# Token tiles of an expert layer gathered by quarter rows and turned by VectorE's 32x32 transpose

**Profile.** One profiled execution on the slowest core, in us unless ns is written; L12 is line 12 of the kernel. 1 busy time (PEld: TensorE's weight loads), 2 busy tenths in 40 slices (PEclk: granted clock), 3 DMA queues, 4 the chain that ended last, 5 costly groups with the idle time before them and its releaser, 6 DMA issues.

```text
span 786.6 us, 18530 instructions
## 1 busy us (share of the span) xinstructions
PE 754.7 (96%) x6658; PEld 614.0 (78%) x6658; DVE 481.4 (61%) x1228; ACT 392.9 (50%) x844; POOL 382.7 (49%) x440
## 2 busy tenths in 40 slices
PE   4887999999999999999999999999999999999995
PEld 2435776776776765979998998998988988988984
DVE  6898898998998897976435344344344344353311
ACT  5997888888888887516233232232232242242200
POOL 0008999899899784045524414423413423423312
PEclk9998999999999999999999999999999999999998
DMA  7785443353353374229814804805715715613213
GB/s 164 215 232 157 115 135 108 105 163 107 105 166 104 92 221 149 64 38 302 270 52 81 267 5 79 267 14 77 257 20 81 246 22 101 225 36 57 42 22 46
DMA packets 51815, 98.49 MB, mean 125 GB/s; under 512 B 12832, under 2 KB 21792, under 8 KB 51744
## 3 DMA queue, kind: packets, MB, share of 16 engines
q1 hardware_dynamic: 40448, 74.55, 30.9%
q0 software_dynamic: 10720, 22.72, 15.3%
q10 hardware_dynamic: 576, 0.29, 0.2%
HBM read 66.38 MB, written 20.53 MB: 110 GB/s over the span
## 4 chain that ended last, share of the span: by engine, by line
PE 81%; DVE 4%; DMA 3%; issue 2%; ACT 1%; POOL 0%; POOLq 0%; DVEq 0%; ACTq 0%
PE ps L799 27%; PE po L816 24%; PE po L711 10%; PE ps L629 9%; PE pt L656 6%; DMA out_rows<-ys,iscat 2%; PE pt L635 2%; PE pt L670 1%; PE pt L643 1%; ACT work L1390 1%; DVE ohlo L1105 1%; DVE hT L1138 0%; DMA xg<-x_rows,rowi 0%; DMA xg<-x_rows,igath 0%; DVE wlo L1013 0%
## 5 line engine op out<-in xcount | busy, mean ns | idle before, releaser
L816 PE MATMUL po<-whi,hT 128*128 128x512 f32 (+1 forms) x640 | 161.2, 396 | 0.1
L799 PE MATMUL ps<-xT,whi 128*128 128x310 f32 (+1 forms) x960 | 159.9, 305 | 0.0
L1537 ACT ACTIVATE hT<-ps 128x310 fp32r<-128x310 f32 x112 | 48.2, 430 | 197.6 <-PE ps L799 197.6
L799 PEld LDWEIGHTS ps<-xT,whi 128*128 128x128 f32 x960 | 142.3, 189 | 0.8
L816 PEld LDWEIGHTS po<-whi,hT 128*128 128x128 f32 (+1 forms) x640 | 118.0, 188 | 25.8 <-DVE hT L1138 0.6
L1299 DVE SCALAR_TENSOR_TENSOR hT<-ps,hT 128x310 fp32r<-128x310 f32 x112 | 53.9, 481 | 133.1 <-ACT hT L1537 133.1
L1604 POOL TENSOR_SCALAR work<-work,rcp 128x576 f32<-128x576 f32 (+1 forms) x160 | 117.7, 745 | 20.5 <-DVE rcp L994 19.5
L1390 ACT ACTIVATE work<-ns,nmax 128x576 f32<-128x576 f32 (+1 forms) x160 | 123.1, 770 | 3.3 <-DVE nmax L981 3.1
L981 DVE CUSTOM_DVE_ANT_0 ns<-ps,slab 128x576 f32<-128x576 f32 (+1 forms) x160 | 119.8, 750 | 7.6 <-PE ps L629 5.9
L1646 POOL DMA_INDIRECT xg<-x_rows,igath x38 | 42.0, 1105 | 155.2 <-DVE ys L1314 73.7
L1659 POOL DMA_INDIRECT out_rows<-ys,iscat x35 | 60.2, 1720 | 96.7 <-DMA out_rows<-ys,iscat 66.6
(11 more groups left out here) (182 smaller groups left out, 1097.3 us busy)
## 6 DMA issues: line engine op xcount, KB each, us to landing
wraw<-in_mw SPq DMA_DIRECT2D x64, 512.0 KB, 10.5
slab<-work SPq DMA_DIRECT2D x33, 288.0 KB, 3.7
qraw<-in_qT SPq DMA_DIRECT2D x64, 144.0 KB, 2.8
vs<-in_v SPq DMA_DIRECT2D x32, 160.0 KB, 2.3
out_rows<-zeros SPq DMA_DIRECT2D x32, 152.0 KB
kraw<-in_kT SPq DMA_DIRECT2D x64, 72.0 KB, 2.4
x_rows<-xnat SPq DMA_DIRECT2D x8, 576.0 KB, 4.1
xg<-x_rows,igath POOLq DMA_INDIRECT x38, 3.7
```

The costliest lines, as they stand in the source:

```text
L799: mm = nc.tensor.matmul(ps[n % 4 // 2][:, n % 2, 0:w], w1s[i][pw][:, c, f * P:(f + 1) * P], x[px][:, c, :], start=j == 0 and c == 0, stop= ...
L816: mm = nc.tensor.matmul(po[0:m, (i + t) % 2, :], hT[px][:, at:at + m], w2s[i][pw][:, c, :], start=j == 0 and c == 0, stop=j == 2 and c == ...
```

**Timings so far.**

| what | value |
|---|---|
| median of 3 runs | 788.86 us (786.73 to 789.63) |
| profiled execution | 788.83 us, span 786.6 us |
| PE busy | 754.7 us, 96% of the span |
| DVE, ACT, POOL busy | 481.4, 392.9, 382.7 us |
| granted clock of TensorE over the span | 0.989 |
| chain of waits that ended last: PE | 81% of the span |
| first layer (L799) and second layer (L816) on the chain | 27% and 24% |
| DVE ys<-po (L1314), looped blocks | x35, 751 ns each |
| POOL xg<-x_rows,igath | x38, 1105 ns each |
| POOL out_rows<-ys,iscat | x35, 1720 ns each |

**Task.**

```python
attn = softmax(q @ k.T / 8 + bias)                  # B, H, S, D = 4, 8, 576, 64
x = (attn @ v).transpose(0, 2, 1, 3).reshape(N, DM)  # N, DM = 2304, 512
noisy = x @ w_gate + log1p(exp(x @ w_noise)) * noise
top2, top2_w = two largest of noisy, softmax of the two
out = zeros(N, DM)
for e in range(8):
    for k in range(2):
        mask = top2[:, k] == e
        h = maximum(x[mask] @ w1[e], 0.0)            # w1[e]: 512 x 1024
        out[mask] += top2_w[mask, k, None] * (h @ w2[e])  # w2[e]: 1024 x 512
```

**Change tried.** The columns of `x_rows` are stored permuted: feature q*128+m stands at place 4*m+q. From block 1's fourth tile on, a tile is gathered with four indirect DMAs instead of one, each fetching for every lane one quarter of a row (512 bytes): the lanes 32q to 32q+31 receive the q-th quarter of the rows, and gather number "band" serves tokens 31*band and on. One VectorE transpose over 32x32 squares then writes the turned tile to `xt` in SBUF, from where ScalarE and VectorE make the high and low parts as before. TensorE's transposes of these tiles are gone. The row numbers for the quarter gathers (`idx4`) are made once: 16 small TensorE products in block 0's first layer spread the list over the bands, and VectorE scales it. The order of GpSimd's work in block 0's tail is changed, and the weight load of block 1's first layer waits for the products. The tiles that TensorE still turns are read with a stride of four elements. (New semaphores and the declarations of unchanged shape are left out.)

```diff
...
     0, 128, 129, 257, 385, 513, 531, 532, 550, 694)
+QS = 4
+BAND = ROWS // QS
+SEG = DM // QS
+TLATE = {1: 3, 3: 4, 7: 0}
...
         keep = cst[:, C_KEEP:C_KEEP + NE * NT]
+        xt = cst[:, C_TRI:C_TRI + DM]
         rowi = sb("rowi", [P, NL + BT], U32)
+        steps32 = sb("steps32", [P, 5])
+        quart = steps32[:, 4:5]
+        idx4 = sb("idx4", [P, (NL + BT) * QS], U32)
         blocks = sb("blocks", [P, NBLK + 1], I32)
-        igath = [sb(f"igath{i}", [P, BT], U32) for i in range(2)]
+        igath = [sb(f"igath{i}", [P, BT * QS], U32) for i in range(2)]
         iscat = sb("iscat", [P, BT], U32)
...
             rsum = tmp("rsum", [P, NL])
-            rpad = tmp("rpad", [P, NL])
+            rpad = tmp("rpad", [P, NL + BT])
             tmp("above", [P, (nc.sbuf_top - 2 * WE * 4 + CD * F * 4 - nc.sbuf_base) // 4])
...
             group, c = divmod(u, NX)
-            dst = xnat[0:XT, :, group * 4 * D:(group + 1) * 4 * D].rearrange("p (a c) (h d) -> p c a h d", a=2, h=4)
-            return dst[:, c], bank[0:XT, :].rearrange("p (h a d) -> p a h d", h=4, a=2)
+            dst = xnat[0:XT, :, :].rearrange("p (a c) (m q) -> p c a q m", a=2, q=CD)
+            return dst[:, c, :, 2 * group:2 * group + 2, :], bank[0:XT, :].rearrange("p (a q m) -> p a q m", a=2, q=2)
...
             at = a * NX + cs[0]
-            return (xnat[0:XT, at:at + len(cs), g * 4 * D:(g + 1) * 4 * D],
-                    bank[0:XT, 0:len(cs) * 4 * D].rearrange("p (c e) -> p c e", c=len(cs)))
+            dst = xnat[0:XT, at:at + len(cs), :].rearrange("p c (m q) -> p c q m", q=CD)
+            return (dst[:, :, 2 * g:2 * g + 2, :],
+                    bank[0:XT, 0:len(cs) * 4 * D].rearrange("p (c q m) -> p c q m", c=len(cs), q=2))
...
             sp.wait_ge(routed_all, 1)
+            sp.wait_ge(bands_ready, 1)
             load_expert(1, second, range(W1C))
...
                 for j in range(4):
-                    mm = tr(bank[0:XT, j * P:(j + 1) * P], OT[:, group * 4 + j, c * XT:(c + 1) * XT], P)
+                    mm = tr(bank[0:XT, :].rearrange("p (a j d) -> p j a d", a=2, j=4)[:, j],
+                            OT[:, group * 4 + j, c * XT:(c + 1) * XT], P)
                 return mm
...
+            def chunk(t, c):
+                return xg[t][0:ROWS, :].rearrange("p (k c) -> p c k", c=CD)[:, c, :]
+
             def xtr0(t, dst):
...
                 for c in range(CD):
-                    mm = tr(dst[:, c * ROWS:(c + 1) * ROWS], xg[t][0:ROWS, c * P:(c + 1) * P], ROWS)
+                    mm = tr(dst[:, c * ROWS:(c + 1) * ROWS], chunk(t, c), ROWS)
                 mm.then_inc(xg_taken, 1)
...
                 for c in range(CD):
-                    mm = tr(pt[i][:, c * ROWS:(c + 1) * ROWS], xg[t][0:ROWS, c * P:(c + 1) * P], ROWS)
+                    mm = tr(pt[i][:, c * ROWS:(c + 1) * ROWS], chunk(t, c), ROWS)
                 mm.then_inc(xg_taken, 1)
...
                             first(i, f, n, j, px, pw, x, HB)
-                        if n in XLATE:
-                            xtr(b, XLATE[n], (i + XLATE[n]) % 2)
                 pe.wait_ge(w_split, (b + 1) * NC)
...
                     second(i, t)
-                    if not last and t < XB:
-                        xtr(b + 1, t, (i + 1 + t) % 2)
...
                     pe.wait_ge(routed_all, 1)
+                if n == CF + 1:
+                    pe.wait_ge(rows_ready, 1)
+                    pe.wait_ge(xlo_done, C_XLO + BT)
+                    for band in range(QS):
+                        for q in range(QS):
+                            mm = nc.tensor.matmul(pt[1][q * 32:(q + 1) * 32, band * NL:(band + 1) * NL],
+                                                  ident[:, band * BAND:band * BAND + 32], rpad[:, BT:NL + BT],
+                                                  start=True, stop=True)
+                    mm.then_inc(bands_ready, 1)
                 for j, (px, pw) in enumerate(PASSES):
...
                 pe.wait_ge(y_done, C_Y + t - 1)
+                if t == XB:
+                    pe.wait_ge(idx4_done, 1)
                 second(0, t, 2 * CF if t == XB else None, between=(lambda: xtr(1, 2, 1)) if t == BT - 1 else None)
...
-            def rows_of(acc, n, first, last):
+            def rows_of(acc, n, first, last, also=None):
                 some = slice(first, first + n)
...
                     after(V.tensor_tensor(rpad[:, some], acc[:, 0:n], rsum[:, some], ALU.add))
+                elif also is not None:
+                    V.tensor_tensor(rpad[:, some], acc[:, 0:n], rsum[:, some], ALU.add).then_inc(also, 1)
+                    V.tensor_tensor(rowi[:, some], acc[:, 0:n], rsum[:, some], ALU.add).then_inc(last, 1)
                 else:
...
             dve.wait_ge(listb_ready, 1)
-            rows_of(ps[1][:, 1, :], NLB, BT, routed_all)
-
+            after(V.memset(rpad[:, NL:NL + BT], float(N)))
+            rows_of(ps[1][:, 1, :], NLB, BT, routed_all, rows_ready)
+
+            def banded():
+                dve.wait_ge(bands_ready, 1)
+                dve.wait_ge(quart_done, 5)
+                V.tensor_scalar(idx4[:, BT * QS:].rearrange("p (t q) -> p q t", q=QS),
+                                pt[1][:, 0:QS * NL].rearrange("p (q t) -> p q t", q=QS),
+                                float(QS), quart, ALU.mult, ALU.add).then_inc(idx4_done, 1)
+
+            banded_cols = "p (i c s) -> p c i s"
+
+            def turned(g, t, loads):
+                dve.wait_ge(xlo_done, C_XLO + g)
+                dve.wait_ge(xg_loaded[t], loads)
+                V.transpose(xt.rearrange("p (b s) -> p b s", s=32), xg[t][:, :].rearrange("p (i r c) -> p i c r", i=QS, c=CD))\
+                    .then_inc(xg_taken, 1)
+
+            def xlow_of(g, t):
+                dve.wait_ge(xhi_done, g + 1)
+                cols = slice(t * ROWS, (t + 1) * ROWS)
+                V.tensor_tensor(xT[1][:, :, cols].rearrange("p c (i s) -> p c i s", i=QS),
+                                xt.rearrange(banded_cols, i=QS, c=CD)[:, :, :, 0:BAND],
+                                xT[0][:, :, cols].bitcast(F32).rearrange("p c (i s) -> p c i s", i=QS), ALU.subtract)\
+                    .then_inc(xlo_done, 1)
+
+            def loads_of(b, t):
+                return 16 * (2 + QS * (b - 1)) if t < XB else 16 * (1 + QS * b)
...
                     if n in XLATE:
-                        t = XLATE[n]
-                        xlow(BT * b + t, (i + t) % 2, t)
+                        xlow_of(BT * b + XLATE[n], XLATE[n])
+                    if n in TLATE and not (last and TLATE[n] < XB):
+                        t = TLATE[n]
+                        of = b if t >= XB else b + 1
+                        turned(BT * of + t, t, loads_of(of, t))
                 for t in range(BT):
                     g = BT * b + t
+                    if not last and 0 < t < XB:
+                        turned(g + BT, t, loads_of(b + 1, t))
                     if not last and 2 * t < NC:
...
                     if not last and t < XB:
-                        xlow(g + BT, (i + 1 + t) % 2, t)
+                        xlow_of(g + BT, t)
...
                 hlow0(n)
+                if n == CF + 1:
+                    banded()
                 if n % 2:
...
+            def xcopy_of(g, t):
+                act.wait_ge(xg_taken, g + 1)
+                nc.scalar.activation(xT[0][:, :, t * ROWS:(t + 1) * ROWS].rearrange("p c (i s) -> p c i s", i=QS),
+                                     xt.rearrange("p (i c s) -> p c i s", i=QS, c=CD)[:, :, :, 0:BAND],
+                                     ACT.Copy).then_inc(xhi_done, 1)
+
             def block_of(k, i, last):
...
                         t = XLATE[n - 1]
-                        xcopy(BT * b + t, (i + t) % 2, t)
+                        xcopy_of(BT * b + t, t)
                     act.wait_ge(h_ready, C_HALVES * b + n + 1)
...
                     if not last and t < XB:
-                        xcopy(BT * (b + 1) + t, (i + 1 + t) % 2, t)
+                        xcopy_of(BT * (b + 1) + t, t)
...
             pool.wait_ge(tri_loaded, 16)
+            for q in range(1, QS):
+                nc.gpsimd.tensor_scalar(steps32[:, q - 1:q], padc, N + q * (P // QS) + 0.5, 0.0, ALU.is_gt, ALU.add)\
+                    .then_inc(quart_done, 1)
+            pool.wait_ge(quart_done, 3)
+            nc.gpsimd.tensor_tensor(steps32[:, 3:4], steps32[:, 0:1], steps32[:, 1:2], ALU.add).then_inc(quart_done, 1)
+            pool.wait_ge(quart_done, 4)
+            nc.gpsimd.tensor_tensor(quart, steps32[:, 3:4], steps32[:, 2:3], ALU.add).then_inc(quart_done, 1)
...
+            xs4 = xs.rearrange("n (q c) -> (n q) c", q=QS)
+
+            def gather4(index, at, t):
+                for band in range(QS):
+                    nc.gpsimd.indirect_dma_start(out=xg[t][:, band * SEG:(band + 1) * SEG], out_offset=None, in_=xs4,
```

(32 more changed lines are left out.)

**Effect.** New time over old: 1.026, so slower.

The changed kernel takes 810.0 us (803.3 to 812.1, four runs) against 788.2 us (four runs): ratio 1.026, interval 1.020 to 1.033. It is 22 us slower, where 783.8 us, 5 us faster, was forecast. The execution that was profiled took 812.1 us, the slowest of the four; its span is 810.3 us against 786.6 us.

The account below looks back on a forecast made before the run. TensorE, never resting through the expert blocks, was taken as the bound: 788.9 - 13.4 (transposes) + 2.2 (index products) + 0.5 (quarter-row gathers) + 5 (stall) = 783.2, with strided reads 783.8 us; range 777.0 to 790.5.

Parts of the forecast that it names:

- The saving: Looped expert blocks: 32 tiles lose their TensorE transposes, 0.42 us each, taking 13.4 us off the chain.
- The step that failed: Later blocks: 20 gathers, five fetches and five scatters fill about 43 us of GpSimd in 55, so the backlog drains.
- The one-time stall: Block 1's second layer: third tile waits for the first one scaled, behind GpSimd's late row fetches; 5 us, once.
- The rival: Seven looped blocks: scatters queue behind gathers and landings, 2 us longer each, about 798 us; slower by over 0.5%: 0.11.
- strided reads: Reads of the permuted rows: a little extra, moving the forecast from 783.2 to 783.8 us.
- The index products: Block 0's first layer: 16 small TensorE products build the banded indices, with a short wait for the row list; 2.2 us.

**Why the prediction was wrong.**

- **The main cause.** The change is 22 us slower (810.0 us for 788.2) because GpSimd must issue 15 more indirect DMAs a block, 1.32 us each, in the same in-order queue as the scatters that add the results to the output. With its waits for landings GpSimd then needs 58.3 to 59.7 us a block, more than TensorE's 55.2, and the scatters fall behind. In every second block the third scatter slips into the next weight load: those of blocks 1, 3 and 5 landed in 10.3, 9.1 and 10.0 us, where the scatter before the first of them took 5.8. VectorE needs the buffer of that scatter before it can go on, and TensorE starves. There are three such stalls of 4.5 to 5.6 us, in blocks 2, 4 and 6, and one of 5.1 us in block 1, 20.6 us in all. An estimated 9.5 us more are lost because TensorE runs at 0.50 of its clock for 18.9 us behind them.
- **What shows it.** With one gather a tile in place of four, and the turns on VectorE, the permuted storage and the index products kept, the kernel took 781.7 us (it leaves out the grouping of tokens into bands). With four gathers put into the kernel before, and no turn moved to VectorE, it took 809.9 us. With all the quarter gathers of the changed kernel, issued in another order, it took 782.3 us.
- **The sum, term by term.** The profiled spans differ by 23.7 us. The looped blocks saved 13.4 us; the part up to the first expert product grew by 4.2 us (4.0 with the permuted storage alone), block 0 with its index products by 1.6, stalls and half clock in the looped blocks cost 30.4, and the end grew by 0.9.
- **The saving was right.** The forecast took 32 tiles of transposes at 0.42 us, 13.4 us, off TensorE's chain. With one gather a tile the looped part took 386.75 us against 400.14 before: 13.4 us.
- **The step that failed** is the sentence that in later blocks 20 gathers, five row fetches and five scatters are about 43 us of GpSimd in 55, so that the backlog drains. That is the work; the waits were left out. GpSimd issues in order, a scatter waits for the landing of the one before it (before the change this was already 66.6 us of its idle time), and everything behind waits with it. In the changed kernel's own trace GpSimd stood idle for 4.1 and 8.6 us in front of the fourth and fifth scatters of block 2, and the first scatter of block 3 went out 59.7 us after that of block 2, while TensorE took 55.2 us for block 3. The backlog grew where it was to drain. With only two gathers a tile, ten issues or 13 us less a block (the kernel leaves out half of each row), it took 782.6 us and stalled nowhere.
- **No term had the landing of a scatter.** The only landing time in the forecast is 3.7 us, for the last fetch of block 1's row weights; that one landed in 2.3 us. A scatter beside a weight load of 4 MB was slow already before the change: the fifth scatter of blocks 1 to 5 landed in 8.5 to 9.3 us, the others in 4.6 to 5.5. There it held nobody; after the change the load stands beside the third or the fourth scatter, and VectorE waits for the third. Holding back the weight load until the third scatter had landed shortened the stalls at the start of blocks 2, 4 and 6 to 1.1 to 1.7 us, but others came up, and the time stayed at 808.4 us: the load sets where a late scatter hurts, not that it is late.
- **The one-time stall was half right.** The forecast named GpSimd's backlog behind block 0 and 5 us in block 1; the stall measured 5.07 us, at the place named. The number owes something to luck. The last row fetch was put near 419 and went out at 423.9, the third tile of block 1's second layer was to start near 418.5 and would have started near 422.2, and the two shifts nearly cancel. By the forecast's own figures the tile would have started at 419.0 (two tiles of 5.54 us after 407.9). It left out the half clock behind the stall: the rest of block 1's second layer took 19.6 us for 16.7, 2.9 us more.
- **The rival was the right one, with too small a price.** The forecast's way to slower was scatters queued behind gathers at 2 us a block, 14 us, about 798 us. Stalls and half clock made it 30.4 us of span.
- **A cost that the sum lacked.** The permuted storage makes the evacuations write with a stride of 16 bytes: 1.1 us instead of 0.59. With it alone the kernel before took 794.9 us for 790.1; the first expert product started 4.0 us later, part of it seen as TensorE waiting 2.2 us for ScalarE's evacuations. The forecast had 0.6 us for strided reads and nothing for the writes. In that kernel the looped blocks, where all tiles are read with the stride, grew by 1.7 us.
- **The index products** with their wait were put at 2.2 us; block 0 grew by 1.6 us.
- **It was the order, not the idea.** With all four gathers a tile, but no more than two between scatters that TensorE waits for, and the rest where GpSimd stood waiting for landings, the kernel took 782.3 us. With the rows stored plainly and the first expert weights laid out to match, it took 777.7 us, 1.4% under the kernel before. All 32 turns, 1.09 us each, are on VectorE in both, and TensorE never waited in the looped blocks.

**What to carry to other kernels.**

When work moves to an engine that issues DMAs, do not compare its busy time with the period: lay its queue out in order, with every wait for a landing in its place, and see when the last thing that others need goes out. A queue that is 78% busy by its rows (43 us of 55) can be over its period. If it is, first fill the waits with the work that has slack; reordering that does not fill them can make things worse (831.3 us here), and a layout that costs stride on the way in may be had for nothing by permuting the weights on the host (782.3 to 777.7 us here).

**What the runs showed of the hardware.**

- An undisturbed indirect DMA of 128 rows takes GpSimd 1.01 us, with 0.30 us to the next, for 32-byte, 512-byte and 2 KB rows alike. Cutting a gather into four by columns multiplies the issue cost by four and moves no byte less. The means are higher: 1.10 us for the looped gathers before and after the change, and 1.46 us in the kernel with one gather a tile. What makes some longer stays open.
- In the looped blocks of the kernel before, a scatter landed in 4.6 to 5.5 us, and one issued beside a weight load of 4 MB in 8.5 to 9.3 us; the changed kernel had up to 10.3 us. The Trainium skill, DMA: Bandwidth & Descriptors, section "Queues, rings and completion order", says that each DMA engine takes turns between its queues packet by packet; that fits, but no run here separates it from other causes.
- VectorE's transpose of 128x512 floats took 1.09 us, reading with a stride of 16 bytes. Whether a plain layout would make it faster was not tried.
